# Gated attention with two mixture stages on one core: the carried phase is applied by one DVE instruction in place of two on POOL

## The chip, the cores and the metric

The kernel runs on one core of a Trainium2 chip. Five engines work side by side: PE (TensorE, matrix products), DVE (VectorE), ACT (ScalarE), POOL (GpSimd) and SP (SyncE, which only issues transfers). The metric is device time in microseconds (us); smaller is better. The inputs and outputs are float32.

## The reference

Three stages follow one another. The first is a linear attention with a complex gate, and only this stage is touched. For each of 4 batches and 8 heads, over 768 time steps with head size 48:

```
mag = sqrt(a_re^2 + a_im^2);  scale = min(mag, 0.999) / (mag + 1e-6)
a   = (a_re + i a_im) * scale                      # complex gate, per step and channel
S_t = a_t * S_{t-1} + k_t v_t^T                    # complex state, 48 x 48
y_t = q_t . Re(S_t)
```

The second stage (24 tiles of 128 tokens, width 384) sends each token to one of 8 experts, relu(x w1) w2 times a gate weight. The third computes max(x w1, x w2, x w3) clipped at 0, times w_out.

## The kernel before

**Attention in chunks.** The 768 steps are cut into 6 chunks of 128; with 4 batches that makes 24 units (`NU`), and two units of the same chunk form a pair, so there are 12 pairs (`NP`). All tiles of a pair have the 128 steps on the partitions and 2 units x 384 channels (768 elements) along them. Instead of stepping, the kernel takes the logarithm of the gate: its log magnitude and its phase are summed over a chunk by a product with a triangular matrix on PE (`gates`, lines 606 and 610), and q and k are then multiplied with the decay (R, Rinv) and with the cosine and sine of the summed phase (`wave`).

**The phase.** `phi` is the arctangent of a_im / a_re, written by ACT (line 303). The summed phase is counted in turns; only its fractional part `frac` is kept (DVE, line 445). A chunk must go on from the phase in which the chunk before it of the same batch ended. For that, the last row of `frac` (partition 127) is sent by a DMA to the tile `carry` on partition 0 (line 198), 3 KB. Two pairs later, POOL multiplies it by -2 pi (line 359) and adds it to row 0 of `phi` (line 363), so that the running sum starts from it. This is done for pairs 2 to 11, ten times. PE waits for the semaphore `carried` ahead of the product with phi (line 606).

**Rounds.** Every engine has a program of its own, written out by hand in a loop over rounds `it`, and runs it strictly in that order; engines meet through semaphores. In round `it` three pairs are under way: pair f = it in front (logarithms, phase), pair m = it-1 in the middle (decays, cosines, products with q and k), pair r = it-2 at the back (scores, outputs, state). In the steady state the order on DVE, by the lines of the profile, is: clamp of `are` 466, mask of scores 370, square maximum of `lnr` 472, `fresh` 388, mask 370, square maximum of `tan` 485 (it writes `tsq`), copy `xo` and `raw_logits` 400/401, `lnr` 491, `frac` 445, `logr` 498, copy `yT` 392, q and k times the decay 507/508, mask 370, products with the cosines `Qcs`/`Kcs` 455, `fresh`, mask, `xo`, second products 455, `frac` 445, `yT` 392. On ACT a round has the logarithm 276 and the exponential 278 of a_re, copies of transposed q and k out of PSUM (236, 238), 285, the squares of `xo` (260), the whole turns 253, 294, a table load 298, the arctangent 303, then 308, 311 and 315, which write `wave`, then again 260, 236, 238, 253 and a table load 271. On POOL a round has two updates of the state (`state<-fresh,decay`, line 344), the tangent (354) and the two instructions on the carried phase. PE's products of scores are line 554, transposes 538 and 544, outputs 571 and 575, the turn back of y 584, updates of the state 594.

Of the kernel before, what the change touches and what calls it, by code (L numbers as in the profile page):

```python
# [12 lines left out]
ALU = mybir.AluOpType  # L13
# [8 lines left out]
TURN = float(2 * np.pi)  # L22
# [10 lines left out]
def gated_attention(nc, q, k, v, a_re, a_im, emb, tau, x_rows, ident, router, flag, xo, x_out, load_weights):  # L33
# [23 lines left out]
    def place(n):  # L57
        return n // B, n % B
# [10 lines left out]
    with ExitStack() as ctx:  # L69
        def sb(name, shape, dt=F32):  # L70
            return ctx.enter_context(nc.sbuf_tensor(name, shape, dt))

        def sem(name):
            return ctx.enter_context(nc.semaphore(name))
# [14 lines left out]
        phi, logr = sb("phi", pair), sb("logr", pair)  # L89
        turn, frac = sb("turn", pair), sb("frac", pair)  # L90
        carry = sb("carry", [1, 2, 2 * DM])
# [6 lines left out]
        causal, causal_turn = sb("causal", [P, P]), sb("causal_turn", [P, P])  # L98
# [15 lines left out]
        s_carry, s_dec = ([sem(f"{n}_loaded{i}") for i in range(2)] for n in ("carry", "decay"))  # L114
# [2 lines left out]
        held, ln_done, rinv_done = sem("a_re_held"), sem("log_a_re_done"), sem("inverse_a_re_done")  # L117
        tan_done, tsq_done, h_done = sem("tangent_done"), sem("tangent_squared"), sem("log_secant_done")
        lm_done, ze_done, l_done = sem("log_magnitude_done"), sem("eps_over_magnitude_done"), sem("log_gate_done")
        phi_done, scaled, carried = sem("phase_done"), sem("carry_scaled"), sem("carry_added")  # L120
        th_made, l_made = sem("turns_made"), sem("log_decay_made")
        n_done, f_done, abs_done = sem("whole_turns_done"), sem("frac_turns_done"), sem("frac_abs_done")
        sn_done, cs_done = sem("sin_done"), sem("cos_done")
# [18 lines left out]
        def stages(it):  # L142
            front = it if it < NP else None
            middle = it - 1 if 1 <= it <= NP else None
            back = it - 2 if 2 <= it < NP + 2 else None
            return front, middle, back
# [3 lines left out]
        def valid(n):  # L150
            return 0 <= n < NU
# [174 lines left out]
        @block.gpsimd  # L326
        def _(pool):
            pool.memset(half_pi[:], float(np.pi / 2))
            pool.memset(log_eps[:], LOG_EPS)
            pool.memset(causal[:], 1.0)  # L330
            pool.memset(causal_turn[:], 1.0 / TURN).then_inc(scaled, 1)
            pool.wait_ge(scaled, 1)
            pool.affine_select(out=causal[:], in_=causal[:], compare_op=ALU.is_ge, fill=0.0, base=0,
                               pattern=[[1, P]], channel_multiplier=-1)
            pool.affine_select(out=causal_turn[:], in_=causal_turn[:], compare_op=ALU.is_ge, fill=0.0, base=0,
                               pattern=[[1, P]], channel_multiplier=-1).then_inc(init, 1)
            router.number(pool, numbered, zeroed)

            def update(n):
                c, b = place(n)  # L340
                if 1 <= c < NCH - 1:
                    pool.wait_ge(u_read, n + 1)
                    pool.wait_ge(y_made, n + 1)
                    pool.tensor_tensor(state[:, b], fresh[:, n % 2],
                                       dec[:, n].unsqueeze(2).to_broadcast([D2, H, D]), ALU.mult
                                       ).then_inc(st_ready, 1)

            for it in range(ROUNDS):
                f, m, r = stages(it)
                if valid(2 * it - 6):  # L350
                    update(2 * it - 6)
                if f is not None:
                    pool.wait_ge(rinv_done, f + 1)
                    pool.tensor_tensor(tan[:], aim[:, f % 2], rinv[:], ALU.mult).then_inc(tan_done, 1)
                if valid(2 * it - 5):
                    update(2 * it - 5)
                if f is not None and f >= 2:
                    pool.wait_ge(s_carry[f % 2], (f // 2) * 16)
                    pool.tensor_scalar(carry[:, f % 2], carry[:, f % 2], -TURN, None, ALU.mult).then_inc(scaled, 1)
                    pool.wait_ge(scaled, f)  # L360
                    pool.wait_ge(phi_done, f + 1)
                    row = phi[0:1].rearrange("p u c -> p (u c)")
                    pool.tensor_tensor(row, row, carry[:, f % 2], ALU.add).then_inc(carried, 1)


        @block.vector
        def _(dve):
            def mask(n, half):
                dve.wait_ge(s_made, 2 * n + half + 1)
                dve.tensor_tensor(score[:, half * HH:(half + 1) * HH], psS,  # L370
                                  causal[:].unsqueeze(1).to_broadcast([P, HH, P]), ALU.mult).then_inc(s_masked, 1)
# [18 lines left out]
            def copy_y(n):  # L390
                dve.wait_ge(y_made, n + 1)
                dve.tensor_copy(yT[:, n % 2], psY).then_inc(y_copied, 1)
# [30 lines left out]
            def finish_turning():  # L423
                dve.wait_ge(en_turned, 1)
                dve.tensor_copy(turned_back[:, :, D2:D2 + E], psE).then_inc(back_ready, 1)
# [35 lines left out]
            for it in range(ROUNDS):  # L461
                f, m, r = stages(it)
                a = 2 * it - 4
                if f is not None:
                    dve.wait_ge(s_a[f % 2], (f // 2 + 1) * 64)
                    dve.tensor_scalar(are[:, f % 2], are[:, f % 2], 1.0 / AR_MAX, AR_MAX, ALU.max,
                                      ALU.min).then_inc(held, 1)
                if valid(a - 1):
                    mask(a - 1, 0)
                if f is not None:  # L470
                    dve.wait_ge(ln_done, f + 1)
                    dve.tensor_tensor_reduce(unread[:], lnr[:], lnr[:], 1.0, 0.0, ALU.mult, ALU.max, ln_sq[:, f:f + 1])
                if it == 0:
                    finish_turning()
                if r is not None:
                    dve.wait_ge(s_dec[r % 2], (r // 2 + 1) * 32)
                if r == NP - 1:
                    judge()
                if valid(a):
                    take_update(a)  # L480
                if valid(a - 1):
                    mask(a - 1, 1)
                if f is not None:
                    dve.wait_ge(tan_done, f + 1)
                    dve.tensor_tensor_reduce(tsq[:], tan[:], tan[:], 1.0, 0.0, ALU.mult, ALU.max,
                                             t_sq[:, f:f + 1]).then_inc(tsq_done, 1)
                if valid(a - 2):
                    copy_x(a - 2)
                if f is not None:
                    dve.wait_ge(h_done, f + 1)  # L490
                    dve.scalar_tensor_tensor(lnr[:], tsq[:], 0.5, lnr[:], ALU.mult, ALU.add).then_inc(lm_done, 1)
                if m is not None:
                    frac_turns(2 * m + 1)
                if f is not None:
                    dve.wait_ge(ze_done, f + 1)
                    if f >= 1:
                        dve.wait_ge(l_made, 2 * f)
                    dve.scalar_tensor_tensor(logr[:], lnr[:], LOG_CAP, rinv[:], ALU.min, ALU.subtract).then_inc(l_done, 1)
                if valid(a - 1):
                    copy_y(a - 1)  # L500
                if r == NP - 1:
                    dve.wait_ge(summed, 1)
                    dve.tensor_copy(flag[:], psG).then_inc(stored, 1)
                if m is not None:
                    dve.wait_ge(s_qk[m % 2], (m // 2 + 1) * 64)
                    dve.wait_ge(r_done, 2 * m + 2)
                    dve.tensor_tensor(qt[:, m % 2], qt[:, m % 2], R[:], ALU.mult).then_inc(qk_done, 1)
                    dve.tensor_tensor(kt[:, m % 2], kt[:, m % 2], Rinv[:], ALU.mult).then_inc(qk_done, 1)
                if valid(a):
                    mask(a, 0)  # L510
                if m is not None:
                    dve.wait_ge(cs_done, m + 1)
                    dve.wait_ge(qk_done, 2 * m + 2)
                    parts(2 * m)
                if valid(a + 1):
                    take_update(a + 1)
                if valid(a):
                    mask(a, 1)
                if valid(a - 1):
                    copy_x(a - 1)  # L520
                if m is not None:
                    parts(2 * m + 1)
                if f is not None:
                    frac_turns(2 * f)
                if valid(a):
                    copy_y(a)
# [1204 lines left out]
```

## Time and profile before

| | |
|---|---|
| time, median of 3 runs | 973.83 us (973.51 to 973.84) |
| time of the profiled execution | 972.39 us |
| its span, first to last instruction | 970.7 us |
| PE busy | 849.3 us, 88% of the span |
| DVE busy | 466.8 us, 48% |
| ACT busy | 382.3 us, 39% |
| POOL busy | 168.6 us, 17% |
| mean granted PE clock | 0.947 of full |

The attention takes the first 296 us, the routing and the experts run to about 650 us, the last stage to the end. The table is of the whole; the rounds of the attention have limits of their own, which only the views by stretch show. The granted clock is 1.00 for 2.4 GHz and 0.50 for 1.2 GHz. The profiled execution has 1.69 us around its span, and is 1.44 us shorter than the median.

### The profile page before, as it was taken

The page shows a single profiled execution, that of the slowest core. Times are in us where ns is not written, and L with a number is a line of the kernel's source. Part 1 is how long each engine was busy: PE and PEld are TensorE (multiplying, and loading weights), DVE is VectorE, ACT ScalarE, POOL GpSimd, SP SyncE. Part 2 cuts the span into 40 slices and gives each one's busy share as a digit, 9 for nine tenths or more (in the row PEclk, how much of TensorE's full clock was granted, in tenths as well). Part 3 has the DMA queues.
Part 4 walks back from the last instruction along what each step waited for, and adds up shares of the span by engine and source line. Part 5 has one row for each costly group of instructions (what it writes and reads, how often), then busy time and mean ns, then how long its engine had stood idle before and what let it go on. Part 6 is the DMA issues. An engine that isn't in the chain of part 4 may idle for free. (4 is left out here: it accounts for less than half of the span.)

```text
span 970.7 us, 15469 instructions
## 1 busy us (share of the span) xinstructions
PE 849.3 (88%) x5233; PEld 749.4 (77%) x5234; DVE 466.8 (48%) x713; ACT 382.3 (39%) x606; POOL 168.6 (17%) x200
## 2 busy tenths in 40 slices
PE   1578989889891399999999999939999999999997
PEld 0367788778781389999999999827888888888886
DVE  4677878777656556265455633325322222222211
ACT  5777677777733044244433412113222221212111
POOL 3223334433300312222222222100000000000000
PEclk9798999998995599999999999979999999999999
DMA  9645556565430163454244411010101010100000
GB/s 180 117 72 122 100 100 120 118 157 139 107 108 18 30 244 96 162 178 142 69 165 143 138 42 41 18 52 30 33 17 49 17 49 16 49 8 25 8 25 33
DMA packets 171874, 80.96 MB, mean 83 GB/s; under 512 B 146292, under 2 KB 164604, under 8 KB 171816
## 3 DMA queue, kind: packets, MB, share of 16 engines
q1 hardware_dynamic: 167848, 68.00, 26.7%
q0 software_dynamic: 3968, 12.19, 3.7%
q8 instruction: 36, 0.59, 0.3%
q14 instruction: 22, 0.18, 0.1%
HBM read 64.38 MB, written 15.77 MB: 83 GB/s over the span
## 5 line engine op out<-in xcount | busy, mean ns | idle before, releaser
L1528 PE MATMUL fbank<-yT,wc 128*128 128x512 f32 x972 | 227.3, 392 | 3.1 <-DVE wc L1613 1.5
L1528 PEld LDWEIGHTS fbank<-yT,wc 128*128 128x128 f32 x972 | 181.0, 188 | 41.3 <-DVE wc L1613 2.5
L1091 PE MATMUL ebank<-w_part,xT 128*128 x558 | 136.2, 398 | 0.4 <-issue 0.4
L1120 PE MATMUL ebank<-w_part,hidT 128*128 x744 | 134.9, 336 | 1.2 <-DVE hidT L1198 1.2
L1120 PEld LDWEIGHTS ebank<-w_part,hidT 128*128 128x128 f32 x744 | 130.5, 188 | 3.8 <-issue 1.5
L1091 PEld LDWEIGHTS ebank<-w_part,xT 128*128 128x128 f32 x558 | 103.3, 190 | 21.6 <-issue 1.0
L1162 ACT ACTIVATE hidT<-ebank 128x512 fp32r<-128x512 f32 x62 | 33.8, 595 | 157.5 <-PE ebank L1105 157.5
L1514 PE MATMUL fbank<-wo,hm 128*128 128x384 f32 x432 | 81.4, 342 | 4.0 <-DVE hm L1593 2.2
L1600 DVE TENSOR_TENSOR top<-fbank,top 128x512 f32<-128x512 f32 x36 | 24.9, 692 | 122.9 <-PE fbank L1528 122.9
L1514 PEld LDWEIGHTS fbank<-wo,hm 128*128 128x128 f32 x432 | 77.4, 191 | 6.9 <-ACT ob L1555 2.7
L554 PE MATMUL bank<-QT,KT 96*128 96x128 f32 x384 | 58.7, 300 | 22.8 <-DVE score L370 21.2
L554 PEld LDWEIGHTS bank<-QT,KT 96*128 96x128 f32 x384 | 50.3, 204 | 29.8 <-issue 20.8
L1555 ACT ACTIVATE ob<-fbank 128x384 f32<-128x384 f32 x24 | 11.8, 491 | 139.3 <-PE fbank L1514 139.3
L1211 DVE TENSOR_SCALAR yb<-ebank,slot_gate 128x384 f32<-128x384 f32 x31 | 19.1, 617 | 87.5 <-PE ebank L1120 87.5
L1562 ACT ACTIVATE top<-fbank 128x512 f32<-128x512 f32 x36 | 21.5, 598 | 94.6 <-PE fbank L1528 94.6
L1182 DVE TENSOR_TENSOR w_part<-wbuf,w_part x14 | 47.0, 3355 | 13.5 <-ACT w_part L1147 13.5
L1603 DVE TENSOR_TENSOR top<-fbank,top 128x512 f32<-128x512 f32 x36 | 24.9, 692 | 47.2 <-PE fbank L1528 47.2
L1198 DVE TENSOR_TENSOR hidT<-ebank,hidT 128x512 fp32r<-128x512 f32 x62 | 40.0, 686 | 9.7 <-ACT hidT L1162 9.7
L1191 DVE TENSOR_SCALAR hid<-ebank 128x512 f32<-128x512 f32 x31 | 21.4, 690 | 48.2 <-PE ebank L1091 48.2
L1147 ACT ACTIVATE w_part<-wbuf x14 | 39.1, 2793 | 0.1
L575 PE MATMUL bank<-score,vt 128*48 128x128 f32 x384 | 36.6, 276 | 2.5 <-DVE score L370 2.5
L606 PE MATMUL bank<-phi,causal_turn 128*128 128x384 f32 x48 | 23.0, 566 | 17.3 <-ACT phi L303 17.3
(211 smaller groups left out, 1261.6 us busy)
## 6 DMA issues: line engine op xcount, KB each, us to landing
wbuf<-in_moe_w_dram SPq DMA_DIRECT2D x16, 1536.0 KB, 8.4
are<-in_a_re_dram SPq DMA_DIRECT2D x24, 192.0 KB, 3.3
aim<-in_a_im_dram SPq DMA_DIRECT2D x24, 192.0 KB, 3.6
qt<-in_q_dram SPq DMA_DIRECT2D x24, 192.0 KB, 3.5
kt<-in_k_dram SPq DMA_DIRECT2D x24, 192.0 KB, 3.5
vt<-in_v_dram SPq DMA_DIRECT2D x24, 192.0 KB, 3.5
x_rows<-xo SPq DMA_DIRECT2D x24, 192.0 KB, 2.4
yt<-y_rows SPq DMA_DIRECT2D x6, 768.0 KB, 4.7
```

The source lines that it names most:

```text
L554: ins = pe.matmul(psS[:, h], KT[:, n % 2, h0 + h], QT[:, n % 2, h0 + h], start=True, stop=True)
L575: ins = pe.matmul(to[side], vt[:, n // 2 % 2, n % 2, h * D:(h + 1) * D], score[:, h], start=c == 0, stop=True)
L1091: ins = pe.matmul(psH[b][:], xT[x_part][:, p, k], w1s[w_part][:, bass.ds(half, 1), k, b * BANK:(b + 1) * BANK].rearrange("p a f -> p (a f) ...
L1120: ins = pe.matmul(psY, hidT[h_part][:, c], w2s[w_part][:, bass.ds(half, 1), c].rearrange("p a d -> p (a d)"), start=n + c == 0, stop=n == ...
L1147: act.activation(half_of(parts[HI], n), half_of(stage, n), ACT.Copy).then_inc(done, 1)
L1162: act.activation(hidT[HI][:, b * CB:(b + 1) * CB], psHT[b], ACT.Copy).then_inc(hT_hi, 1)
L1182: dve.tensor_tensor(half_of(parts[LO], n), half_of(stage, n), half_of(parts[HI], n), ALU.subtract).then_inc(done, 1)
L1198: dve.tensor_tensor(hidT[LO][:, b * CB:(b + 1) * CB], psHT[b], hidT[HI][:, b * CB:(b + 1) * CB], ALU.subtract).then_inc(hT_lo, 1)
L1514: ins = pe.matmul(psO, hm[a][:, p, f, t * P:(t + 1) * P], wo[b][:, f], start=n + f == 0, stop=n == 2 and f == FC - 1)
L1528: ins = pe.matmul(psU[f % 2][j][:], wc[a][:, j, k, f * P:(f + 1) * P], yT[b][:, p, k], start=n + k == 0, stop=n == 2 and k == KD - 1)
L1600: dve.tensor_tensor(top[:, f % 2], psU[f % 2][1][:], top[:, f % 2], ALU.max).then_inc(u_two, 1)
L1603: dve.tensor_tensor(top[:, f % 2], psU[f % 2][2][:], top[:, f % 2], ALU.max).then_inc(u_max, 1)
```

## The change

POOL's two instructions are taken out. In their place one DVE instruction computes carry * (-2 pi) + phi on row 0 (1 x 768 elements). It stands after the mask of the scores and ahead of the first products with the cosines. It waits for the carried row's transfer and for the arctangent, and raises `carried`. The semaphore `scaled` served POOL's own order, and once at the start; only that use remains, under the name `filled`.

```diff
             for it in range(ROUNDS):                       # POOL
...
                 if valid(2 * it - 5):
                     update(2 * it - 5)
-                if f is not None and f >= 2:
-                    pool.wait_ge(s_carry[f % 2], (f // 2) * 16)
-                    pool.tensor_scalar(carry[:, f % 2], carry[:, f % 2], -TURN, None, ALU.mult).then_inc(scaled, 1)
-                    pool.wait_ge(scaled, f)
-                    pool.wait_ge(phi_done, f + 1)
-                    row = phi[0:1].rearrange("p u c -> p (u c)")
-                    pool.tensor_tensor(row, row, carry[:, f % 2], ALU.add).then_inc(carried, 1)
...
                 if valid(a):                               # DVE
                     mask(a, 0)
+                if f is not None and f >= 2:
+                    dve.wait_ge(s_carry[f % 2], (f // 2) * 16)
+                    dve.wait_ge(phi_done, f + 1)
+                    row = phi[0:1].rearrange("p u c -> p (u c)")
+                    dve.scalar_tensor_tensor(row, carry[:, f % 2], -TURN, row, ALU.mult, ALU.add).then_inc(carried, 1)
                 if m is not None:
                     dve.wait_ge(cs_done, m + 1)
                     dve.wait_ge(qk_done, 2 * m + 2)
                     parts(2 * m)
```

DVE's order in round 3, from `lnr` to the first products with the cosines, before (the names are tiles, the brackets semaphores waited for):

```order
L491 SCALAR_TENSOR_TENSOR lnr<-tsq,lnr 128x768 [waits log_secant_done]
L445 SCALAR_TENSOR_TENSOR frac<-turn,bank 128x384 [waits carry_loaded1,sin_done,whole_turns_done]
L498 SCALAR_TENSOR_TENSOR logr<-lnr,rinv 128x768 [waits log_decay_made,eps_over_magnitude_done]
L392 COPY yT<-bank 112x512 [waits y_made]
L507 TENSOR_TENSOR qt<-qt,R 128x768 [waits decay_done,qk_loaded0]
L508 TENSOR_TENSOR kt<-kt,Rinv 128x768
L370 TENSOR_TENSOR score<-bank,causal 128x512 [waits scores_made]
L455 TENSOR_TENSOR Qcs<-qt,wave 128x768 [waits k_turned,q_turned,update_made,qk_decayed,cos_done]
```

And the same place in the changed kernel, whose lines are numbered 7 less here:

```order
L484 SCALAR_TENSOR_TENSOR lnr<-tsq,lnr 128x768 [waits log_secant_done]
L438 SCALAR_TENSOR_TENSOR frac<-turn,bank 128x384 [waits carry_loaded1,sin_done,whole_turns_done]
L491 SCALAR_TENSOR_TENSOR logr<-lnr,rinv 128x768 [waits log_decay_made,eps_over_magnitude_done]
L385 COPY yT<-bank 112x512 [waits y_made]
L500 TENSOR_TENSOR qt<-qt,R 128x768 [waits decay_done,qk_loaded0]
L501 TENSOR_TENSOR kt<-kt,Rinv 128x768
L363 TENSOR_TENSOR score<-bank,causal 128x512 [waits scores_made]
L508 SCALAR_TENSOR_TENSOR phi<-carry,phi 1x768 [waits phase_done,carry_loaded1]
L448 TENSOR_TENSOR Qcs<-qt,wave 128x768 [waits k_turned,q_turned,update_made,qk_decayed,cos_done]
```

One instruction has come in behind the mask, and nothing ahead of it has moved.

POOL's order in rounds 5 and 6, before (`state` is the update of the state, `tan` the tangent):

```order
L354 TENSOR_TENSOR tan<-aim,rinv 128x768 [waits inverse_a_re_done]
L344 TENSOR_TENSOR state<-fresh,decay 96x384 [waits y_made,update_read]
L359 TENSOR_SCALAR carry<-carry 1x768 [waits carry_loaded1]
L363 TENSOR_TENSOR phi<-phi,carry 1x768 [waits phase_done,carry_scaled]
L344 TENSOR_TENSOR state<-fresh,decay 96x384 [waits y_made,update_read]
L354 TENSOR_TENSOR tan<-aim,rinv 128x768 [waits inverse_a_re_done]
```

And in the changed kernel, the same rounds:

```order
L344 TENSOR_TENSOR state<-fresh,decay 96x384 [waits y_made,update_read]
L354 TENSOR_TENSOR tan<-aim,rinv 128x768 [waits inverse_a_re_done]
L344 TENSOR_TENSOR state<-fresh,decay 96x384 [waits y_made,update_read] x2
L354 TENSOR_TENSOR tan<-aim,rinv 128x768 [waits inverse_a_re_done]
L344 TENSOR_TENSOR state<-fresh,decay 96x384 [waits y_made,update_read] x2
```

The two updates of the state now follow each other, with nothing between them.

## Rows read from the trace of the kernel before

**Rows 1.** Windows, one per round: busy us and count by engine, granted clock, DMA, GB/s.

```profile
87.44:108.92 21.48, 18.43 (x160) 16.46 (x155) 16.54 (x27) 16.28 (x29) 5.65 (x4) 0.92 0.56 112
...
130.40:152.19 21.79, 19.29 (x179) 17.58 (x176) 17.19 (x27) 16.29 (x29) 9.05 (x5) 0.92 0.55 110
...
195.16:216.94 21.78, 19.28 (x179) 17.57 (x176) 17.18 (x27) 16.28 (x29) 9.04 (x5) 0.92 0.67 148
216.94:240.27 23.33, 21.70 (x185) 19.21 (x184) 17.20 (x27) 16.40 (x29) 9.05 (x5) 0.85 0.58 154
```

**Rows 2.** Timeline of ACT: start us, us, work, idle before it.

```profile
181.55 0.93 ACT L315 ACTIVATE wave<-turn,half_pi 128x768 f32<-128x768 f32 x1
...
189.64 0.84 ACT L276 ACTIVATE lnr<-are 128x768 f32<-128x768 f32 x1 [0.39 <-DVE are L466]
...
194.29 0.84 ACT L285 ACTIVATE tsq<-tsq 128x768 f32<-128x768 f32 x1 [1.21 <-DVE tangent_sq_max L485]
```

**Rows 3.** Timeline of DVE, one round, 176 to 183 us.

```profile
176.34 1.55 DVE L498 SCALAR_TENSOR_TENSOR logr<-lnr,rinv 128x768 f32<-128x768 f32 x1 [0.27 <-ACT rinv L294]
...
180.16 0.68 DVE L370 TENSOR_TENSOR score<-bank,causal 128x512 f32<-128x512 f32 x1
182.51 0.96 DVE L455 TENSOR_TENSOR Qcs<-qt,wave 128x768 f32<-128x768 f32 x1 [1.67 <-ACT wave L315]
```

**Rows 4.** Timeline of POOL, 176 to 220 us.

```profile
176.27 2.12 POOL L359 TENSOR_SCALAR carry<-carry 1x768 f32<-1x768 f32 x1
179.37 2.54 POOL L363 TENSOR_TENSOR phi<-phi,carry 1x768 f32<-1x768 f32 x1 [0.98 <-ACT phi L303]
187.66 0.83 POOL L344 TENSOR_TENSOR state<-fresh,decay 96x384 f32<-96x384 f32 x1 [5.75 <-PE bank L575]
191.43 1.82 POOL L354 TENSOR_TENSOR tan<-aim,rinv 128x768 f32<-128x768 f32 x1 [2.95 <-ACT rinv L278]
...
219.52 0.82 POOL L344 TENSOR_TENSOR state<-fresh,decay 96x384 f32<-96x384 f32 x1 [4.48 <-PE bank L575]
```

**Rows 5.** The tile carry: ns min/median/max, first and last start; transfers.

```profile
L198 SPq DMA_DIRECT2D carry<-frac x10: 517/542/1039, 29.5 to 219.4; - x10
L359 POOL TENSOR_SCALAR carry<-carry x10: 2117/2714/2908, 43.2 to 243.8; 1x768 f32<-1x768 f32 x10
...
DMA to landing us min/median/max: 1.8/2.9/4.1
```

**Rows 6.** Timeline of DVE: logr in a round in which POOL is quiet.

```profile
90.10 0.96 DVE L498 SCALAR_TENSOR_TENSOR logr<-lnr,rinv 128x768 f32<-128x768 f32 x1 [0.27 <-ACT rinv L294]
```

**Rows 7.** Timeline of DVE, later in the same order: tsq, yT, logr.

```profile
63.98 1.06 DVE L485 CUSTOM_DVE_ANT_0 tsq<-tan 128x768 f32<-128x768 f32 x1
...
210.23 0.69 DVE L392 COPY yT<-bank 112x512 f32<-112x512 f32 x1 [0.21 <-PE bank L575]
...
219.61 1.55 DVE L498 SCALAR_TENSOR_TENSOR logr<-lnr,rinv 128x768 f32<-128x768 f32 x1 [0.27 <-ACT rinv L294]
...
233.56 0.69 DVE L392 COPY yT<-bank 112x512 f32<-112x512 f32 x1 [1.48 <-PE bank L575]
```

**Rows 8.** Timeline of PE: restarts after the mask, and the product with phi.

```profile
180.98 1.13 PE L554 MATMUL bank<-QT,KT 96*128 96x128 f32 x8 [2.49 <-DVE score L370]
...
183.69 0.81 PE L606 MATMUL bank<-phi,causal_turn 128*128 128x384 f32 x2
...
224.27 2.05 PE L554 MATMUL bank<-QT,KT 96*128 96x128 f32 x8 [1.63 <-DVE score L370]
```

**Rows 9.** Windows around PE's restarts and of its slow stretches.

```profile
178.40:180.80 2.40, 0.09 (x1) 0.00 (x0) 2.40 (x4) 2.40 (x4) 1.43 (x1) 1.00 0.33 9
...
203.60:206.80 3.20, 3.20 (x17) 3.13 (x17) 2.81 (x4) 0.36 (x1) 0.00 (x0) 0.50 0.44 87
...
224.40:230.80 6.40, 6.40 (x27) 5.72 (x28) 5.03 (x8) 2.88 (x6) 0.79 (x1) 0.50 0.32 64
...
337.60:340.00 2.40, 2.21 (x5) 1.83 (x6) 0.56 (x1) 0.48 (x1) 1.58 (x3) 0.50 0.56 115
```

More of the change, by code:

```diff
@@ L119, in gated_attention @@
         lm_done, ze_done, l_done = sem("log_magnitude_done"), sem("eps_over_magnitude_done"), sem("log_gate_done")
-        phi_done, scaled, carried = sem("phase_done"), sem("carry_scaled"), sem("carry_added")
+        phi_done, carried, filled = sem("phase_done"), sem("carry_added"), sem("consts_filled")
         th_made, l_made = sem("turns_made"), sem("log_decay_made")
@@ L330, in _ @@
             pool.memset(causal[:], 1.0)
-            pool.memset(causal_turn[:], 1.0 / TURN).then_inc(scaled, 1)
-            pool.wait_ge(scaled, 1)
+            pool.memset(causal_turn[:], 1.0 / TURN).then_inc(filled, 1)
+            pool.wait_ge(filled, 1)
             pool.affine_select(out=causal[:], in_=causal[:], compare_op=ALU.is_ge, fill=0.0, base=0,
```

## The prediction

> **What bounds the kernel now.** I read the views in this order: windows by round, then the timelines of ACT, DVE, POOL and PE inside one round, then the waits that are longer than in the other rounds. The change touches only the attention, so what counts is what sets the length of a round there, not the 88% that PE is busy over the whole.
>
> The windows are cut from one `lnr` (line 491) to the next. Seven of the eight windows in the steady part take 21.48 to 21.79 us, and the last takes 23.33 [rows 1]. PE counts as busy for 19.5 of 21.48 us, but its records overlap, and it stands idle 1.6 to 3.1 us in a row once a round, waiting for the mask [rows 8]. So PE does not set the pace. A round is set by a chain that goes from engine to engine, followed here through one round:
> - ACT writes the cosines until 182.48 [rows 2], and DVE, which has waited 1.67 us for them, starts `Qcs` at 182.51 [rows 3].
> - DVE's products, its copy of x, ACT's squares and copies, the whole turns, then `frac`, `yT` and the clamp of `are` on DVE lead to ACT's logarithm at 189.64, which waits for the clamp [rows 2].
> - POOL's tangent starts at 191.43 on what ACT made of the logarithm, and ACT's line 285 at 194.29 waits for DVE's `tsq`, made from it [rows 4, 2]. From there ACT runs without a gap to the next cosines.
>
> POOL's tangent is on this chain. Its two instructions on the carried phase are not: they lie at 176.27 to 181.91 [rows 4], and PE asks for their result only at 183.69, 1.78 us later, without waiting for it [rows 8].
>
> **What is removed.** (1) POOL's 10 scalings, at a median of 2.71 us [rows 5], and 10 additions, 2.54 us in the round shown [rows 4]. Some 46 us of POOL's work go. As work it is worth nothing, because POOL is idle there, and afterwards until 187.66 [rows 4].
>
> (2) What the scaling does to DVE. `logr` takes 0.96 us where POOL is quiet [rows 6] and 1.55 us at 176.34, when the scaling had started 0.07 us before it [rows 3, 4]. That is 0.59 us more. I count three such rounds, with `logr` at 133.07, 176.34 and 197.83. Three others, 219.61 among them, have the same 1.55 us although no scaling runs: there an update of the state, which stays, has started 0.09 us before it (219.52) [rows 4, 7]. So three stretches of 0.59 go, and three stay unless the timing of PE changes. In the early rounds a scaling falls on `tsq` instead, once, at 63.98: 1.06 us against the 0.96 that 768 elements take [rows 7, 6].
>
> The Trainium skill (SBUF — State Buffer, "SBUF: two separate sides") says that a DVE instruction with two inputs in SBUF and a POOL instruction shut each other out for the whole instruction. The trace agrees that there is a conflict, and differs on its length: by the rule `logr` would have waited for the scaling's remaining 2.05 us, and the row shows 0.59. By the rule the sum below would be about 1.3 us, since the long wait in (6) would shrink further; I go by the row.
>
> **What is added.** (3) Ten DVE instructions on 1 x 768 elements. No such row exists. The nearest is the same kind on 128 x 768: 0.96 us [rows 6]. From above, POOL's scaling of this very row took up to 2.91 us [rows 5]. From below it can't cost less than nothing. I take 0.96, since it is the same engine, kind and length. It goes into the gap between the mask and `Qcs`. That gap is 1.67 us now and 1.67 + 0.59 = 2.26 us where `logr` is no longer stretched [rows 3, 6]. So it costs nothing; without that cover it would cost 10 x 0.96 = 9.6 us.
>
> (4) Its waits. The arctangent was done when POOL's addition started at 179.37, and DVE leaves the mask at about 180.8, or 0.6 earlier in future, so it is there in time [rows 3, 4]. The carried row is sent a round ahead (last issue 219.4, last use 243.8) and lands within 4.1 us [rows 5]. Behind the instruction stand only DVE's own products, which wait for the cosines anyway. SP waits for `carried` of an earlier round, so no transfer moves.
>
> (5) `carried` comes at about 180.8 + 0.96 = 181.8 instead of 181.9, and 0.6 us earlier where `logr` is short. PE, released by the same mask, asks for it 2.7 us after its restart (180.98 to 183.69) [rows 8]. It never waits.
>
> **Where a shorter `logr` shows.** (6) It shortens DVE's way to the mask, and so PE restarts 0.59 us earlier; the chain of the round doesn't run through it. The round from 87.44, with `logr` at 0.96, takes the same 21.48 us [rows 1, 6]. It shows only where PE is late. In three rounds `yT` waits for PE: 0.21 us at 145.47 and at 210.23, and 1.48 us at 233.56 [rows 7]. Each follows a stretch at granted clock 0.50 right after PE's restart: 3.2 us and more in the first two, 6.4 us in the third [rows 9]. These are just the windows that are longer: 21.79, 21.78 and 23.33 against 21.48 [rows 1]. In the first two `logr` had been stretched by the scaling; with PE 0.59 us earlier, more than 0.21, the wait is gone, which gives 0.31 and 0.30 us. Into the third PE comes earlier by the same 0.59, of which the round itself has moved 0.30, so its wait shrinks by 0.29.
>
> **The sum**: 0.10 (`tsq`) + 0.31 + 0.30 + 0.29 = 1.0 us. The profiled execution should go from 972.39 to about 971.4. The median of the runs lies 1.44 above that execution, and takes the same step: 973.83 - 1.0 = **972.8 us**.
>
> What the slow stretches do elsewhere makes this rough. PE begins the experts at half clock, and the full clock is granted at about 340.0 us [rows 9]. If that moment stays and the work starts 1.0 us earlier, 0.5 us of the gain goes back. I estimate 0.5 to 1.5 us for this case alone, 972.3 to 973.3 us.
>
> **Rivals.**
> - *The long slow stretch becomes a short one* (0.28). At 224.27 PE restarts when the clock has just fallen, and it stays low for 6.4 us; at 203.6, with PE already restarted at 202.47, it is low for 3.2 us [rows 8, 9]. If PE restarts about 1 us earlier at 224, it may be the short kind, and the window of 23.33 falls to 21.48: 0.10 + 0.31 + 0.30 + 1.85 = 2.6 us, 971.2 us. Against it: the slow stretches are not tied to one length of wait. After 2.49 us of idleness at 180.98 the clock stays at 1.00 [rows 8, 9].
> - *Nothing moves* (0.17). The waits on PE were already covered, or the new instruction stretches something as the scaling did. Then it is 973.8 us, within 0.4.
> - *The DVE instruction doesn't fit into its gap* (0.05, slower). One row on one partition might be as dear on DVE as on POOL. At 2.71 us it would overrun the gap of 2.26 by 0.45 in seven rounds and the gap of 1.67 by 1.04 in three: 3.2 + 3.1 = 6.3 us, 980.1 us. It decides from 1.67 us on. Against it: every DVE row of 768 elements takes 0.55 to 0.96 us unless stretched.
> - *More slow stretches* (0.08, slower). An earlier restart moves PE's idle time, and the clock may then fall where it does not now. Two rounds that are now undisturbed could get the long stretch: 2 x 1.85 - 1.0 = 2.7 us slower, 976.5 us. For it: two executions of nearly the same work have windows of 21.48 and 23.33. Against it: less waiting is being added up, not more.
>
> **How the numbers follow.** My forecast holds 0.42, the others as given. A change of this kernel can be told from none at about 0.2%, or 1.95 us. The forecast lies within that, but for its edges; the long stretch turned short lies beyond it. So faster 0.29, same 0.62, slower 0.09. The range takes in the long stretch with some room for the later stages, and a single added slow stretch on the other side (about 1.0 over before): 970.5 to 974.9 us.
>
> **What the profile after would show.** POOL has 20 instructions fewer. The new DVE row takes 0.96 us, starts right behind the mask, and the idle time of `Qcs` behind it is 0.8 to 1.4 us, still released by ACT's `wave`. `logr` is 0.96 us in all rounds but those in which an update of the state has just started. The product with phi (line 606) waits for nobody. Undisturbed rounds keep 21.48 us. I would be wrong if these change, if `Qcs` waits for the new instruction, or if the slow stretches fall elsewhere, which would outweigh everything I have summed.

## The result

The changed kernel takes 969.16 us (median of 6 runs, 967.57 to 972.67), against 973.67 us before (6 runs, 973.0 to 973.98): a ratio of 0.996, 95% interval 0.9944 to 0.9975. It is 4.5 us faster where 1.0 was predicted, and outside the range. Six more runs on another chip gave 970.38 us beside 973.72. Over all 12 runs of the changed kernel and 123 of the kernel before, the means are 969.9 and 973.7: 3.8 us, 95% interval 2.8 to 4.8 (resampling the runs). Single runs scatter in both kernels: 969.9 to 975.66 us over the 123 of the kernel before (standard deviation 1.1), 967.57 to 972.67 over the 12 of the changed one (1.8). The profile after (967.57 us, span 965.8) is the changed kernel's fastest run, so one profile of each is not enough here.

**The profile after.** First the rows that answer to [rows 5], for the tile `carry`:

```profile
L198 SPq DMA_DIRECT2D carry<-frac x10: 516/544/1322, 29.6 to 219.2; - x10
L508 DVE SCALAR_TENSOR_TENSOR phi<-carry,phi x10: 935/936/936, 50.4 to 244.8; 1x768 f32<-1x768 f32 x10
...
DMA to landing us min/median/max: 2.3/2.9/3.8
```

The new instruction takes 0.94 us (0.96 predicted), ten times. Its place on DVE in two rounds, with `logr` (line 491 here), the mask (363), the phase (508) and `Qcs` (448), beside [rows 3]:

```profile
197.97 1.55 DVE L491 SCALAR_TENSOR_TENSOR logr<-lnr,rinv 128x768 f32<-128x768 f32 x1 [0.27 <-ACT rinv L294]
...
201.78 0.68 DVE L363 TENSOR_TENSOR score<-bank,causal 128x512 f32<-128x512 f32 x1
202.38 0.94 DVE L508 SCALAR_TENSOR_TENSOR phi<-carry,phi 1x768 f32<-1x768 f32 x1
204.13 0.96 DVE L448 TENSOR_TENSOR Qcs<-qt,wave 128x768 f32<-128x768 f32 x1 [0.81 <-ACT wave L315]
...
219.45 0.96 DVE L491 SCALAR_TENSOR_TENSOR logr<-lnr,rinv 128x768 f32<-128x768 f32 x1 [0.27 <-ACT rinv L294]
...
222.66 0.68 DVE L363 TENSOR_TENSOR score<-bank,causal 128x512 f32<-128x512 f32 x1
223.26 0.94 DVE L508 SCALAR_TENSOR_TENSOR phi<-carry,phi 1x768 f32<-1x768 f32 x1
225.61 0.96 DVE L448 TENSOR_TENSOR Qcs<-qt,wave 128x768 f32<-128x768 f32 x1 [1.41 <-ACT wave L315]
```

It starts right behind the mask, and `Qcs` still waits for ACT's cosines: 0.81 us in the first round and 1.41 in the second, predicted as 0.8 to 1.4. `logr` is 1.55 us in one round and 0.96 in the other. POOL tells why:

```profile
197.88 0.83 POOL L344 TENSOR_TENSOR state<-fresh,decay 96x384 f32<-96x384 f32 x1 [4.49 <-PE bank L573]
209.28 0.82 POOL L344 TENSOR_TENSOR state<-fresh,decay 96x384 f32<-96x384 f32 x1 [10.57 <-PE bank L573]
213.06 1.82 POOL L354 TENSOR_TENSOR tan<-aim,rinv 128x768 f32<-128x768 f32 x1 [2.95 <-ACT rinv L278]
218.47 0.83 POOL L344 TENSOR_TENSOR state<-fresh,decay 96x384 f32<-96x384 f32 x1 [3.59 <-PE bank L573]
```

The update of the state began at 197.88, 0.09 us before `logr`; at 218.47 it began a microsecond ahead and did not meet it. The same holds in the other rounds: 1.54, 1.55 and 1.28 us at 111.76, 133.51 and 176.47, each with an update 0.1 to 0.35 us ahead, and 0.96 elsewhere. PE, beside [rows 8], with the product with phi (line 604), which waits for nobody:

```profile
202.60 1.13 PE L552 MATMUL bank<-QT,KT 96*128 96x128 f32 x8 [1.60 <-DVE score L363]
...
205.32 0.81 PE L604 MATMUL bank<-phi,causal_turn 128*128 128x384 f32 x2
...
223.49 1.13 PE L552 MATMUL bank<-QT,KT 96*128 96x128 f32 x8 [1.90 <-DVE score L363]
...
226.21 0.81 PE L604 MATMUL bank<-phi,causal_turn 128*128 128x384 f32 x2
```

ACT's part of the chain, beside [rows 2]: the cosines, the logarithm, and line 285, with the waits of before (0.39 and 1.21):

```profile
203.17 0.92 ACT L315 ACTIVATE wave<-turn,half_pi 128x768 f32<-128x768 f32 x1
...
211.26 0.84 ACT L276 ACTIVATE lnr<-are 128x768 f32<-128x768 f32 x1 [0.39 <-DVE are L459]
...
215.91 0.84 ACT L285 ACTIVATE tsq<-tsq 128x768 f32<-128x768 f32 x1 [1.22 <-DVE tangent_sq_max L478]
```

The windows by round, beside [rows 1]:

```profile
86.52:109.10 22.58, 19.53 (x159) 17.57 (x156) 17.44 (x29) 16.29 (x29) 3.55 (x2) 0.85 0.53 107
109.10:130.84 21.74, 20.14 (x185) 18.06 (x184) 18.02 (x28) 16.28 (x29) 4.37 (x3) 0.92 0.55 111
130.84:152.33 21.49, 19.50 (x194) 16.92 (x194) 17.83 (x29) 16.29 (x29) 3.47 (x3) 1.00 0.56 111
152.33:173.81 21.48, 19.58 (x180) 17.09 (x176) 17.41 (x28) 16.28 (x29) 3.47 (x3) 0.92 0.57 112
173.81:195.30 21.49, 19.89 (x184) 18.04 (x184) 17.68 (x28) 16.28 (x29) 4.37 (x3) 0.92 0.56 112
195.30:216.78 21.48, 19.49 (x194) 16.91 (x194) 17.83 (x28) 16.28 (x29) 3.47 (x3) 1.00 0.65 141
216.78:238.27 21.49, 18.61 (x188) 16.48 (x186) 17.23 (x28) 16.29 (x29) 3.48 (x3) 1.00 0.58 144
```

The undisturbed rounds keep 21.48 us, as predicted. From 130.84 to the end of the steady part every round takes 21.48 or 21.49 us, although two of them contain a stretch at half clock (0.92 as mean); `logr` takes 0.96 and 1.28 us in those two. The round of 23.33 us has no counterpart there. There are two longer rounds, earlier; in them `yT` waits for PE, beside [rows 7]:

```profile
102.37 0.69 DVE L385 COPY yT<-bank 112x512 f32<-112x512 f32 x1 [1.00 <-PE bank L573]
...
124.13 0.69 DVE L385 COPY yT<-bank 112x512 f32<-112x512 f32 x1 [0.18 <-PE bank L573]
```

The wait of 1.00 us follows the stretch at 92.8, which is as long as the one of [rows 9] at 224.4. At the places of [rows 9] there is none:

```profile
92.80:99.20 6.40, 5.97 (x26) 5.62 (x27) 4.99 (x9) 2.88 (x5) 0.00 (x0) 0.50 0.52 93
203.60:206.80 3.20, 3.17 (x22) 2.29 (x20) 2.67 (x4) 0.50 (x1) 0.00 (x0) 1.00 0.50 101
224.00:230.80 6.80, 5.81 (x60) 4.78 (x59) 5.39 (x9) 3.28 (x8) 0.04 (x1) 1.00 0.32 65
336.00:338.40 2.40, 2.40 (x7) 1.91 (x6) 0.00 (x0) 0.00 (x0) 0.97 (x1) 0.50 0.75 266
```

So in this pair of profiles the attention is 2.6 us shorter (the first instruction after it, ACT's `n<-ss`, starts at 298.25 before and at 295.65 after). Of these, 2.0 us are there by the last `lnr` (240.27 and 238.27). The other 0.6 come behind the last window of [rows 1]: from that `lnr` to the last copy of x the kernel before takes 54.11 us and the changed one 53.51.

```profile
294.38 0.56 DVE L400 COPY xo<-bank 128x384 f32<-128x384 f32 x1 [1.23 <-PE bank L584]
```

```profile
291.78 0.56 DVE L393 COPY xo<-bank 128x384 f32<-128x384 f32 x1 [1.23 <-PE bank L582]
```

PE's first product of the experts comes 2.83 us earlier, and gives 0.5 back, since it starts further ahead of the rise of the clock (334.96 to 338.4 at 0.50, against 337.79 to 340.0). The remaining 2.6 us of the 4.9 between the spans come later, 1.6 of them at the very end. PE's last four groups of products, the first of them before and after:

```profile
950.85 4.96 PE L1514 MATMUL fbank<-wo,hm 128*128 128x384 f32 x18 [2.24 <-DVE hm L1593]
```

```profile
947.66 3.42 PE L1512 MATMUL fbank<-wo,hm 128*128 128x384 f32 x18 [2.24 <-DVE hm L1591]
```

Both restart after the same wait of 2.24 us. Before, the clock is then at 0.50 from 951.2 to 954.4, and the group takes 4.96 us. After, it stays at 1.00: 3.42 us. Nothing in the change touches this place.

### The profile page after: what moved, and what is told of

Its sections match the earlier page's. It is cut to its first block and busy times, and to the rows that moved or that the text cites. A ratio compares the mean times of both kernels' runs of the same rounds, so it can differ in the third digit from the quotient of the medians.

```text
span 965.8 us, 15459 instructions
## 1 busy us (share of the span) xinstructions
PE 851.2 (88%) x5233; PEld 749.3 (78%) x5234; DVE 472.8 (49%) x723; ACT 382.3 (40%) x606; POOL 122.0 (13%) x180
```

## The experiments

Each run is compared with runs of the kernel before on its own chip (medians 973.55 to 974.06). "Excess" is the length of six steady rounds (from the sixth `lnr` to the twelfth) over 6 x 21.48 us, read from the windows or the start times of `lnr` in the run's profile.

**Both kernels again.**

> The kernel before, unchanged, for a second profile and the spread of its times. Theory 1 (the waits inside the attention's rounds set the difference): the rounds of this profile repeat, with waits of the copy yT on PE and one long stretch at granted clock 0.50, and the attention ends at 296 to 297 us. Rival (the difference between the kernels is only where the clock happens to fall in one execution): this profile may look like that of the changed kernel, with the attention ending at 294 us. Time in both cases 973 to 974 us.

> The changed kernel, unchanged, for a second profile. Theory 1: about 969 us, the attention ends within 1 us of 294.4, and its runs differ from each other by the slow stretches of the later stages (about 1.6 us each). Rival: the attention ends anywhere from 294 to 298 us, and the runs with 970 us and more are those in which it ended late.

Measured: 973.85 us (972.58 to 975.27) and 970.38 us (968.3 to 971.79). The first profile has a round of 23.44 us again, at another place (175.12). The second does not look like the first profile after: it has a round of 23.06 and 2.2 us of excess, and `n<-ss` starts at 298.74. So theory 1's "within 1 us" fails, and the late end of the attention is what the rival expected of a run of more than 970 us. The clock falls elsewhere in each execution of one and the same kernel.

**POOL's pair back, and the two halves, in the whole kernel.** In the first, POOL does both on a spare row, in the changed kernel:

```diff
                 if valid(2 * it - 5):
                     update(2 * it - 5)
+                if f is not None and f >= 2:
+                    pool.tensor_scalar(spare[:, 0], spare[:, 0], -TURN, None, ALU.mult).then_inc(filled, 1)
+                    pool.wait_ge(filled, f)
+                    pool.wait_ge(phi_done, f + 1)
+                    pool.tensor_tensor(spare[:, 1], spare[:, 1], spare[:, 0], ALU.add).then_inc(spared, 1)
```

> The changed kernel, with POOL doing its scaling and its addition again at the old place, on a spare row that nobody reads. Theory 1 (POOL's scaling stretches logr and tsq on DVE, and PE then restarts late): the gain goes back, 972.5 to 974 us, logr 1.55 us in three or more rounds where a scaling has just started. Rival A (what helps is that the result no longer comes from POOL, late): it stays at 969 us. Rival B (clock alone): anywhere between 968 and 975 us, whatever logr takes.

Measured: 971.88 us, half-way. `logr` is 1.53 to 1.56 us in all seven rounds from 112 us on. But the run has a cost of its own: POOL's addition now meets DVE's new instruction. DVE and POOL in one round:

```profile
155.92 1.55 DVE L500 SCALAR_TENSOR_TENSOR logr<-lnr,rinv 128x768 f32<-128x768 f32 x1 [0.27 <-ACT rinv L296]
...
160.33 1.95 DVE L517 SCALAR_TENSOR_TENSOR phi<-carry,phi 1x768 f32<-1x768 f32 x1
```

```profile
155.83 2.12 POOL L361 TENSOR_SCALAR spare<-spare 1x768 f32<-1x768 f32 x1
158.94 2.52 POOL L364 TENSOR_TENSOR spare<-spare 1x768 f32<-1x768 f32 x1 [0.98 <-ACT phi L305]
```

The 0.94 us became 1.95, the gap is full, and undisturbed rounds take 21.6 us instead of 21.48.

So I put back the scaling alone (the first two added lines, from one half of the spare row to the other):

> The changed kernel, with POOL doing the scaling alone again at the old place, on a spare row, and no addition, so that the DVE instruction for the phase meets nothing of POOL's. If the stretched logr is what cost the kernel before its time: 972 to 974 us, logr 1.55 us in nearly every round from the fifth on. If the stretched logr costs little: within 1 us of the changed kernel, 969 to 971 us.

Measured: 971.92 us, which is 2.05 us above the changed kernel (mean against mean, interval 0.9 to 3.2), and still 1.75 below the kernel before. Its excess is 2.9 us. The scaling is a cause, though not of all.

Then one half of the change in the kernel before, the scaling on DVE and the addition on POOL:

```diff
# POOL
-                    pool.wait_ge(s_carry[f % 2], (f // 2) * 16)
-                    pool.tensor_scalar(carry[:, f % 2], carry[:, f % 2], -TURN, None, ALU.mult).then_inc(scaled, 1)
# DVE, behind the mask
+                if m is not None and m + 2 < NP:
+                    dve.wait_ge(s_carry[m % 2], (m // 2 + 1) * 16)
+                    dve.tensor_scalar(carry[:, m % 2], carry[:, m % 2], -TURN, None, ALU.mult).then_inc(scaled, 1)
```

> The kernel before, with one half of the change: the scaling is done by DVE in the same gap, a round ahead; the addition stays on POOL. Theory 1 (the scaling is what disturbs): 969 to 970 us, like the changed kernel; logr is stretched only where an update of the state has just started. Rival A (the addition's place counts): 973 to 974 us, as before.

Measured: 971.34 us (969.41 to 972.06), between the two expectations. It is 2.4 below the kernel before (2.8 by means, interval 2.1 to 3.6): more than half of the gain. Last, a spare DVE instruction in the gap of the kernel before (`dve.scalar_tensor_tensor(spare[:, 2], spare[:, 0], -TURN, spare[:, 1], ALU.mult, ALU.add)`):

> The kernel before, with a spare DVE instruction of the same kind and size as the new one in the same place, which nobody waits for; POOL keeps its pair. If the gap hides it: within 1 us of the kernel before, and the wait of Qcs behind it shrinks by the 0.94 us. If POOL's addition, which runs at the same time, stretches it beyond the gap (as in the run with POOL's pair back, where it took 1.96 us): Qcs no longer waits for the cosines and rounds grow by 0.1 to 0.2 us each, 1 to 2 us in all.

Measured: 972.77 us (971.49 to 974.46), no slower than before. POOL's addition stretches it to 1.96 us and fills the gap, and the excess is 3.2 us, yet the total is 1.0 below (0.7 by means, interval 0.1 to 1.3). The attention alone cannot explain the totals.

**The attention by itself.** Both kernels, cut off behind it; they leave out the routing, the experts and the last stage:

```diff
+            with nc.Block() as last:        # waits for the rows' stores, copies one tile to the output
...
+            return
             n_good = nc.values_load(flag[0:1, 0:1], min_val=0, max_val=P)
```

> The kernel before, cut off behind the attention: no routing, no experts, no last stage; one tile of rows is copied to the output. Gives the attention's own time as a mean over many executions. Theory 1 (the rounds of the attention hold all of the difference of 3.4 to 4.5 us): this one takes 3.4 us or more longer than the same cut of the changed kernel. Theory 2 (the attention holds about 2 us, and the rest is one slow stretch of 1.6 us that the last stage of the changed kernel happens to miss): the two cuts differ by 1.5 to 2.5 us.

> The changed kernel, cut off in the same way. Theory 1: 3.4 us or more below the other cut. Theory 2: 1.5 to 2.5 us below it.

> The cut of the kernel before, again. If the attention holds 2.4 us of the gain: 302.8 us, and 2 to 3 us above the cut of the changed kernel. If it holds nearly all: 3.4 us or more above it.

> The cut of the changed kernel, again: 300.4 us if the attention holds 2.4 us of the gain, 299.5 us or less if it holds nearly all.

Measured: 302.76 and 300.36 us, again 302.46 and 300.07. Both pairs are 2.4 us apart by medians; over all 10 and 12 runs the means differ by 2.0, interval 1.1 to 2.8. That is theory 2 for the attention. With the 3.8 of the whole, 1.8 us are left for the later stages, with an uncertainty of about 1.3. (The cuts ran on several chips; the kernel before has medians of 973.55 to 974.06 on them.)

The two halves, cut in the same way:

> The changed kernel with POOL's scaling back on a spare row, cut off behind the attention. If the stretched logr is the cause: 302 to 303 us, as before. If not: 300.4 us, like the cut of the changed kernel.

> The kernel with the scaling on DVE and the addition left on POOL, cut off behind the attention like the two cuts before (302.76 us before, 300.36 us changed). If the scaling on POOL was what cost the attention its time: 300 to 301 us. If the addition counts as much: 301.3 to 302 us.

Measured: 302.52 us with the scaling back, which is the time of the kernel before (1.9 above the changed cut, interval 0.9 to 2.9). And 302.05 us (300.44 to 303.49) for the scaling on DVE: 0.7 below the kernel before, interval -0.2 to 1.7, and 1.2 above the changed cut, interval 0.0 to 2.4. That lies above both expected ranges, and does not settle how much the addition adds. With the scaling back the attention takes its old time, yet the whole kernel stayed 1.75 us (1.1 to 2.3) below the kernel before: that rest comes from the later stages, with an attention as long as before to within 0.8 us. Rounds with the scaling back, and POOL's scaling with DVE's `logr` at 178.6:

```profile
109.22:132.68 23.46, 21.83 (x185) 19.23 (x184) 18.05 (x28) 16.41 (x29) 7.06 (x4) 0.85 0.52 103
132.68:154.48 21.80, 20.17 (x185) 18.04 (x184) 18.07 (x28) 16.30 (x29) 7.06 (x4) 0.92 0.55 110
154.48:175.98 21.50, 19.49 (x194) 16.93 (x194) 17.85 (x28) 16.30 (x29) 6.20 (x4) 1.00 0.56 112
```

```profile
178.56 2.12 POOL L360 TENSOR_SCALAR spare<-spare 1x768 f32<-1x768 f32 x1
...
178.65 1.54 DVE L496 SCALAR_TENSOR_TENSOR logr<-lnr,rinv 128x768 f32<-128x768 f32 x1 [0.27 <-ACT rinv L295]
```

`logr` is stretched by 0.6 us again, and the excess is 2.95 us. Now four of the same rounds of the changed kernel, cut (second run):

```profile
110.22:131.71 21.49, 19.89 (x184) 18.06 (x184) 17.67 (x29) 16.29 (x29) 4.38 (x3) 0.92 0.56 113
131.71:153.19 21.48, 19.48 (x194) 16.92 (x194) 17.82 (x29) 16.28 (x29) 3.47 (x3) 1.00 0.56 111
174.67:196.16 21.49, 19.58 (x180) 17.58 (x176) 17.42 (x29) 16.29 (x29) 3.47 (x3) 0.92 0.56 112
217.64:239.12 21.48, 18.60 (x188) 16.47 (x186) 17.23 (x29) 16.29 (x29) 3.47 (x3) 1.00 0.58 144
```

Here every round is 21.48 or 21.49 us, although two of them contain a slow stretch (0.92 as mean clock). The excess over all profiles follows the scaling only in part. Where POOL's scaling stands at the old place (ten profiles) it is 2.5 to 3.2 us, and each has just one round over 23 us. Where it does not (eight profiles, without the two further down in which the mask is moved) it is 0.0, 0.0, 0.3, 2.0, 2.2, 2.2, 3.8 and 3.9. The means are 2.9 and 1.8 us, 1.1 apart, interval 0.0 to 2.1; the two ranges overlap.

What does sort the rounds is the pair of granted clock and `logr`. In the last seven steady rounds of the same 18 profiles:

| mean granted clock of the round | `logr` 0.96 us | `logr` 1.23 to 1.28 us | `logr` 1.53 us and more |
|---|---|---|---|
| 1.00 | 21.48 to 21.50 us (10 rounds) | 21.48 to 21.50 (6) | 21.47 to 21.50 (22), 21.64 and 21.65 in the 4 with the overfull gap |
| 0.92 | 21.47 to 21.49 (17) | 21.49 to 21.51 (5) | 21.74 to 21.81 (36) |
| 0.85 | 22.45 to 22.84 (9, all in the first of the seven rounds) | 23.06 to 23.11 (5) | 23.32 to 23.47 (12) |

It makes no difference to a round, to within 0.1 us, whether the scaling or an update of the state has stretched `logr`. Slow stretches are about as frequent with the scaling (48 of 70 rounds) as without (36 of 56), but 38 of those 48 rounds meet a long `logr`, and only 10 of those 36. One of the middle column, from the second profile of the changed kernel:

```profile
196.74:219.80 23.06, 21.46 (x184) 19.25 (x184) 17.74 (x29) 16.29 (x29) 4.38 (x3) 0.85 0.68 158
```

```profile
199.40 1.25 DVE L491 SCALAR_TENSOR_TENSOR logr<-lnr,rinv 128x768 f32<-128x768 f32 x1 [0.27 <-ACT rinv L294]
```

**Later stages moved.** One or two spare ACT instructions behind the attention, 0.83 us each, in both kernels. Shown is the form with two; the one with one has neither the semaphore nor the wait:

```diff
                 if f is not None:
                     whole_turns(2 * f)
+            for i in range(2):
+                act.activation(turn[:], frac[:], ACT.Copy).then_inc(abs_done, 1)
+                act.wait_ge(abs_done, NP + i + 1)
```

> The kernel before, with one spare ACT instruction (about 0.84 us) behind its last one of the attention: every later stage starts that much later, the attention itself is the same. Theory 2 (part of the gain lies in the later stages and hangs on when they start against the clock's falls): the time does not rise by 0.84 us but by something else between -0.8 and +2.5. If the later stages are a fixed length: 974.4 to 974.8 us, 0.8 above the kernel before.

> The same with two such instructions, about 1.7 us. Fixed length of the later stages: 975.3 to 975.7 us, 1.7 above the kernel before. Theory 2: another step than 0.84 us from the run with one.

> The changed kernel with one spare ACT instruction (0.84 us) behind the attention. Fixed length of the later stages: 970.2 to 971.2 us, 0.8 above the changed kernel, and still 3.4 to 4.5 us below the kernel before with the same delay. Theory 2: the distance to the kernel before with the same delay moves towards the 2.4 us that the cuts behind the attention show.

> The changed kernel with two such instructions (1.7 us). Fixed length: 971.0 to 972.1 us. Theory 2: the distance to the kernel before with the same two instructions is 1 to 3 us, and the mean over no, one and two instructions is about 2.4 us.

Measured, medians: before 973.84 and 974.89, changed 970.89 and 972.12. The kernel before rises by only 0.1 us for the first 0.83, the changed one by 1.0; by means it is 0.4 and 1.2, with intervals that overlap. By means the distance is 3.0 and 2.7 us instead of 3.8, with intervals of 1 us to either side. This points the way of theory 2, a distance that depends on when the later stages begin, but the intervals overlap; that the mean over the three is 2.4, as I expected, is a miss (3.2).

**PE restarted earlier, in another way.** The mask moved ahead of the products with the decay:

```diff
                 if valid(a - 1):
                     copy_y(a - 1)
+                if valid(a):
+                    mask(a, 0)
...
-                if valid(a):
-                    mask(a, 0)
                 if f is not None and f >= 2:
```

> The changed kernel with the mask of the scores ahead of the products of q and k with the decay, so that PE restarts about 1.8 us earlier. If PE's late restart behind the mask is what makes rounds longer after a stretch at half clock: rounds of 21.5 us throughout, the copy yT waits for PE hardly anywhere, and 1 to 3 us less than the changed kernel (967 to 969 us). If not: 970 us, or more where the products then come late for the cosines.

> The same, cut off behind the attention. If PE's late restart is the cause: 298 to 299.5 us, against 300.36 for the changed kernel. If not: 300.4 us or more.

Measured: 971.79 us and, cut, 301.42 us: 1.9 and 1.2 above the changed kernel (by means 1.6, interval 0.4 to 2.7, and 0.9, interval -0.4 to 2.3). The whole kernel is slower, against what I expected. PE in one round of the cut:

```profile
156.91 1.13 PE L552 MATMUL bank<-QT,KT 96*128 96x128 f32 x8 [0.17 <-DVE score L363]
...
163.80 0.42 PE L569 MATMUL bank<-QT,state 96*48 96x128 f32 x4 [2.72 <-DVE score L363]
```

PE restarts at once, but then waits 2.72 us for the second mask, ahead of the outputs. The idle time has moved from one place to the next, closer to the outputs that `yT` needs, and a slow stretch (164.4 to 168.0) begins just there. This round takes 22.18 us, as do two others of that profile, with PE late for the masks that come next. With the waits that it moves, restarting PE earlier is no gain here, and no kernel of this study beats the changed one.

## Why the prediction was wrong

- **What bounds a round, and (1) to (5).** These held. POOL has 180 instructions instead of 200, its pair was off the chain, undisturbed rounds are 21.48 us in both kernels, the new instruction takes 0.94 us and hides in the gap, and neither its waits nor the product with phi cost anything. The rival of the overfull gap fell with the row of 0.94. Only beside POOL's addition, in two of the experiments, did the gap overflow, by 0.16 us a round.
- **(2), the scaling stretches `logr`.** The scaling is a cause of the gain, shown by its return: putting it back alone gives the attention its old time (302.52 against 302.76) and the whole kernel 2.05 us of 3.8. One detail was off: three stretches would stay, I said; in the profile after three stay and one is partial, in other rounds, because PE's timing moved.
- **(6) and the sum: the step that failed.** The price that (6) gave one late round held: 0.3 us for `logr` at 1.55 instead of 0.96 us in a round of clock 0.92, and again 0.3 between 1.25 and 1.55 in the rounds over 23 us. What failed is the count. I took the slow stretches and the stretched `logr` from one execution, and let the sum end at 240.27. But the stretches fall elsewhere in each execution, and the kernel before meets most of them with a long `logr`, the changed one few: with the scaling at its place six rounds lost 2.5 to 3.2 us in ten profiles of ten, without it nothing in two, 0.3 in one and 2 to 4 in five. And behind 240.27 the attention gives 0.6 us more in the two first profiles, a term that I had put at nothing. In the attention the terms summed to 1.0 and measured 2.0 (1.1 to 2.8). That the scaling acts through `logr` and PE's restart is argued from the table and the waits, not shown by an experiment that moves `logr` alone. The prediction did name slow stretches that fall elsewhere as the sign by which it would be wrong.
- **The later stages.** This is the other term that failed, and the larger part of what was missing. I took them as carrying the step along, or giving 0.5 us of it back. They added 1.8 us, with an uncertainty of 1.3. In the two first profiles it is one slow stretch of the last stage, which costs 1.6 us: it is present in both profiles of the kernel before that reach it unshifted, and absent in both of the changed kernel. It is also in the profile with the scaling back and in the one with the mask moved. But it is absent in the profiles with the pair back, with the scaling on DVE and with the spare DVE instruction, and two of these have POOL's scaling. So it does not go with the scaling; whether it goes with anything else in the change stays open, and the shifted runs settle no more than that.
- **The rivals.** "The long slow stretch becomes a short one" (2.6 us, 971.2) agrees to the tenth with the profile after in the attention, and that is luck. A long stretch is there in that profile too, at 92.8, in a round of 22.58 us; 0.6 of the 2.6 come behind the last round, which the rival did not count. As a mean over executions 2.6 is within the interval for the attention and too little for the whole. "Nothing moves" and "more slow stretches" did not come: the gain is clear of noise, and disturbed rounds are about as frequent in both.
- **The median and the profiled execution.** The forecast step of 1.0 was added to a median. With executions that differ by 5 us, a profile of each kernel, the one of before 1.3 us below its mean and that of after 2.3 below its own, could not carry a sum to the tenth.

## What to carry to other kernels

An instruction on an engine with time to spare can cost another engine time when the two meet: look for the same instruction with two durations, and for what had just begun on the other engine. When the granted clock falls for some stretches of a profile, read only the undisturbed rounds as the kernel's own, and treat the disturbed ones as one draw; sort them over several profiles by the clock and by the instruction in question, as in the table. A sum must also run to the end of the stage, and not only over its steady rounds. The effect of a change on the disturbed rounds needs means over many executions, and a cut of the stage by itself is the quickest way to them.

## What the runs showed of the hardware

- A POOL scaling of one row of 768 elements takes 2.12 us, but delays a DVE instruction that starts 0.07 to 0.09 us behind it by only 0.59. The Trainium skill (SBUF — State Buffer, "SBUF: two separate sides") has the two exclude each other for the whole instruction; the rows at 178.56 and 178.65 show 1.54 us where that would give about 3.
- The one-row DVE instruction rose from 0.94 to 1.95 us beside POOL's addition. That delay of 1.01 us is nearly the 1.13 us that the addition still had to run (158.94 + 2.52 against 160.33).
- One DVE instruction on 1 x 768 elements costs 0.94 us, and on 128 x 768 elements 0.96 us; so the number of partitions hardly counts there.
- PE's clock went to 0.50 at different times in different executions of the same kernel. It was at 0.50 behind a wait of 1.63 us in one place, and stayed at 1.00 behind one of 2.49 us in another [rows 8, 9].
